# Reordered weight splitting, halved expert loads, a rearranged slot chain and a second output queue in a fused attention, MLP and soft-MoE kernel

### What does this kernel compute?

```python
# q, k, v: (4, 8, 576, 64); mask is causal in blocks of 64
scores = q @ k.T / 8;  attn = softmax(where(block_i >= block_j, scores, -1e9));  x = attn @ v   # (2304, 512)
h = x @ w_in                                                         # (512, 2048)
g = where(h >= 1, h, where(h <= -1, 0, (h + 1) ** 2 / 4))
x = g @ w_out                                                        # (2048, 512)
logits = x @ phi                                                     # (512, 32): 8 experts x 4 slots
d = exp(logits - logits.max(0));  d /= d.sum(0) + 1e-9
slot_input = d.T @ x
slot_out[e] = maximum(slot_input[e] @ w1[e], 0) @ w2[e]              # w1 (8, 512, 1024), w2 (8, 1024, 512)
c = exp(logits - logits.max(1));  c /= c.sum(1) + 1e-9
out = c @ slot_out                                                   # (2304, 512) float32
```

### Which lines change?

- GpSimd subtracts the low part of the first weight tile after the normalising of the fourth phase instead of after that of the second; the three tiles that follow keep their order behind it.
- The first-layer tiles of experts 6 and 7, which lie in four ring buffers of the MLP weights, are loaded in four halves, each when its ring buffer has been read, and not both after the last MLP step.
- In the slots' chain VectorE copies the logits (now rows 96 to 127 of the sum) before the totals and beside ScalarE's exponential, which covers 96 rows; the turning takes all 128 rows. The multiplication of the slot sums by the reciprocal totals is gone: the selection matrix of the next matmul is multiplied instead, while the slot sums are still being computed.
- The output has 18 buffers in place of six. Every fourth tile (7 of the 24 transfers) is sent from ScalarE's queue, and the others from SyncE's.

```diff
+        sel_tot = place("sel_tot", [P, SLOTS])
...
-        NO = 6
-        o_sb = [place(f"o_sb{i}", [P, DM], F32, c_at + 2048 * i) for i in range(NO)]
+        o_sb = [place(f"o_sb{i}", [P, DM], F32, tile_at[8] + 2048 * i) for i in range(NT - 2)]
+        o_sb += [place(f"o_sb{i}", [P, DM], F32, c_at + 2048 * (i + 2 - NT)) for i in range(NT - 2, NT)]
...
+        pool_split_at = {PRO_PHASES + f: f for f in range(POOL_SPLITS)}
...
+        out_on_act = lambda k: k % 4 == 0
...
 def sp_program():
-                    elif n < 8:
-                        sp.wait_ge(s_y, Y_USED(MLP_STEPS - 1))
...
+            def load_half(f):
+
+                n, half = divmod(f - STREAM[-N_RING], 2)
+                w = DC * EF // 2
+                sp.wait_ge(s_y, Y_USED(FF * last + f))
+                sp.dma_start(w1_sb[6 + n][:].rearrange("p c n -> p (c n)")[:, w * half:w * half + w],
+                             w1[6 + n].rearrange("(p c) n -> p (c n)", p=P)[:, w * half:w * half + w]
+                             ).then_inc(s_e[6 + n], 16)
...
+                if t - second_tick(FF * last) in [2 * f for f in STREAM[-N_RING:-1]]:
+                    load_half((t - second_tick(FF * last)) // 2)
...
-            for n in (6, 7):
-                load_expert(n)
             load_rest(9)
+            load_half(STREAM[-1])
...
             for k in range(NT):
+                if out_on_act(k):
+                    continue
...
 def pe_program():
             def side_turn_d(u):
                 b = bank_of["turn_d", u]
                 pe.wait_ge(s_lg, u + 1)
+                pe.wait_ge(s_d, u + 1)
...
-                    mm = pe.transpose(bank[:, b, 64 * j:64 * j + 64], exp_all[0:64, P * j:P * j + P],
-                                      ident[0:64, 0:64])
+                    mm = pe.transpose(bank[:, b, P * j:P * j + P], exp_all[:, P * j:P * j + P], ident[:])
...
             pe.wait_ge(s_slotin, 1)
+            pe.wait_ge(s_acc, UNITS)
             pe.wait_ge(s_diag, DIAG_PICK)
             for c in range(DC):
-                mm = pe.matmul(bank[:, 6, SLOTS * c:SLOTS * c + SLOTS], slot_in[:, c:DM:DC], sel_sum[0:ROWS, 0, :],
+                mm = pe.matmul(bank[:, 6, SLOTS * c:SLOTS * c + SLOTS], slot_acc[:, c:DM:DC], sel_tot[0:ROWS, :],
                                start=True, stop=True)
...
 def act_program():
-                act.activation(exp_all[:, :], bank[:, bank_of["sum", u], 0:U], ACT.Exp, bias=col(c_neg), scale=1.0,
-                               accum_out=col(c_sum)).then_inc(s_d, 1)
+                act.activation(exp_all[0:ROWS, :], bank[0:ROWS, bank_of["sum", u], 0:U], ACT.Exp,
+                               bias=small[0:ROWS, c_neg:c_neg + 1], scale=1.0,
+                               accum_out=small[0:ROWS, c_sum:c_sum + 1]).then_inc(s_d, 1)
...
-                if k >= NO:
-                    act.wait_ge(s_out[k % NO], OUT_DONE(k - NO))
-                act.activation(o_sb[k % NO][:], bank[:, k % 4, :], ACT.Copy).then_inc(s_oa, 1)
+                act.activation(o_sb[k][:], bank[:, k % 4, :], ACT.Copy).then_inc(s_oa, 1)
+                if out_on_act(k):
+                    act.wait_ge(s_oa, k // 2 + 1)
+                    for here, there in rows_of(k):
+                        act.dma_start(out[there, :], o_sb[k][here, :]).then_inc(s_out, 16)
...
 def dve_program():
                 dve.tensor_scalar(col(c_neg), col(new), -1.0, None, ALU.mult).then_inc(s_lmax, 1)
+                if u:
+                    dve.wait_ge(s_dturn, u)
+                dve.tensor_copy(exp_all[ROWS:P, :], bank[ROWS:P, bank_of["sum", u], 0:U]).then_inc(s_lg, 1)
...
             def side_total(u):
...
-                dve.tensor_copy(exp_all[SLOTS:2 * SLOTS, :],
-                                bank[SLOTS:2 * SLOTS, bank_of["sum", u], 0:U]).then_inc(s_lg, 1)
...
+            dve.wait_ge(s_tot, UNITS + 2)
+            dve.wait_ge(s_diag, DIAG_PICK)
+            dve.tensor_scalar(sel_tot[0:ROWS, :], sel_sum[0:ROWS, 0, :], small[0:ROWS, c_tot:c_tot + 1], None,
+                              ALU.mult).then_inc(s_slotin, 1)
             side_slots(last)
-
-            dve.wait_ge(s_tot, UNITS + 2)
-            dve.wait_ge(s_acc, UNITS)
-            dve.tensor_scalar(slot_in[:], slot_acc[:], small[0:ROWS, c_tot:c_tot + 1], None,
-                              ALU.mult).then_inc(s_slotin, 1)
...
-                if k >= NO:
-                    dve.wait_ge(s_out[k % NO], OUT_DONE(k - NO))
-                dve.tensor_copy(o_sb[k % NO][:], bank[:, k % 4, :]).then_inc(s_ov, 1)
+                dve.tensor_copy(o_sb[k][:], bank[:, k % 4, :]).then_inc(s_ov, 1)
...
 def pool_program():
-                if t in split_w_at and split_w_at[t] < POOL_SPLITS:
-                    split_w_lo(split_w_at[t])
+                if t in pool_split_at:
+                    split_w_lo(pool_split_at[t])
```

More of the change, by code:

```diff
@@ L150, in build @@
         so_r = place("so_r", [P, DM], F32R, YT_AT)
-        slot_in = place("slot_in", [ROWS, DM], F32, YT_AT + 2048)
         st_sb = place("st_sb", [P, DC, SLOTS], F32, YT_AT + 4096)
@@ L324, in build @@
         s_o, s_oa, s_ov = sem("s_o"), sem("s_oa"), sem("s_ov")
-        s_out = [sem(f"s_out{i}") for i in range(NO)]
+        s_out = sem("s_out")
         ZERO_SEL, ZERO_ALL = 3, 4
@@ L359, in build @@
         col = lambda n: small[:, n:n + 1]
+        row = lambda n: small[0:ROWS, n:n + 1]
         quarter = col(0)
@@ L380, in drained @@
             if kind == "sum":
-                return s_lg, where[0] + 1
+                return s_tot, where[0] + 1
             if kind == "turn_d":
@@ L388, in rows_of @@
             u, j = divmod(k, NJ)
[L389 to L400, removed]
+            t0, t1 = [S * (2 * (u % 2) + n // 3) + 64 * (3 * (u // 2) + n % 3) for n in (2 * j, 2 * j + 1)]
+            if t1 == t0 + 64:
+                return [(slice(0, P), slice(t0, t0 + P))]
+            return [(slice(0, 64), slice(t0, t0 + 64)), (slice(64, P), slice(t1, t1 + 64))]
+        OUT_COUNT = 16 * sum(len(rows_of(k)) for k in range(NT))
+        out_on_act = lambda k: k % 4 == 0
+        assert STREAM[-N_RING:] == list(range(FF - N_RING, FF)) and len(STREAM) % N_RING == 0
         QUARTERS = [(GROUP, 0), (GROUP + 1, 0)]
@@ L493, in load_rest @@
             def load_rest(n):
+                assert n == 9
                 kind, e = order[n]
@@ L565, in sp_program @@
                     sp.wait_ge(s_ov, k // 2 + 1)
[L566 to L569, removed]
+                for here, there in rows_of(k):
+                    sp.dma_start(out[there, :], o_sb[k][here, :]).then_inc(s_out, 16)
+            sp.wait_ge(s_out, OUT_COUNT)
         def pe_program():
@@ L725, in layer1 @@
                             if n == 0 and c == 0:
-                                pe.wait_ge(s_e[e], 16)
+                                pe.wait_ge(s_e[e], 32 if e >= 6 else 16)
                             mm = pe.matmul(bank[32 * j:32 * j + SLOTS, 2 * g + n, :], st_sb[:, c, :],
@@ L1049, in side_total @@
                     dve.wait_ge(s_alpha, u)
-                    dve.scalar_tensor_tensor(out=col(c_tot), in0=col(c_tot), scalar=col(c_alpha), in1=col(c_sum),
+                    dve.scalar_tensor_tensor(out=row(c_tot), in0=row(c_tot), scalar=row(c_alpha), in1=row(c_sum),
                                              op0=ALU.mult, op1=ALU.add).then_inc(s_tot, 1)
                 else:
-                    dve.tensor_copy(col(c_tot), col(c_sum)).then_inc(s_tot, 1)
-                dve.tensor_copy(exp_all[SLOTS:2 * SLOTS, :],
-                                bank[SLOTS:2 * SLOTS, bank_of["sum", u], 0:U]).then_inc(s_lg, 1)
+                    dve.tensor_copy(row(c_tot), row(c_sum)).then_inc(s_tot, 1)
             def side_turn_d(u):
-                v = bank[:, bank_of["turn_d", u], 0:64 * NJ].rearrange("p (j a s) -> p j a s", j=NJ, a=2)
+                v = bank[:, bank_of["turn_d", u], 0:P * NJ].rearrange("p (j a s) -> p j a s", j=NJ, s=SLOTS)
                 dve.wait_ge(s_dturn, u + 1)
@@ L1062, in side_turn_d @@
                 dve.tensor_copy(d_tok[:], v[:, :, 0, :]).then_inc(s_dtok, 1)
-                dve.tensor_copy(l_tok[:, NJ * u:NJ * u + NJ, :], v[:, :, 1, :]).then_inc(s_dtok, 1)
+                dve.tensor_copy(l_tok[:, NJ * u:NJ * u + NJ, :], v[:, :, ROWS // SLOTS, :]).then_inc(s_dtok, 1)
             def side_slots(u):
@@ L1112, in dve_program @@
             side_turn_d(last)
-            tot = small[:, c_tot:c_tot + 1]
+            tot = small[0:ROWS, c_tot:c_tot + 1]
             dve.wait_ge(s_tot, UNITS)
```

### Where does the old version spend its time?

The page is one execution under the profiler, slowest core; times in us unless marked ns, Lnnn a source line. Parts: engine busy times, 40 slices in busy tenths (PEclk is TensorE's granted clock), DMA queues, the critical chain, the costliest instruction groups (busy, mean ns, idle before and its releaser), DMA issues.

```text
span 672.5 us, 20152 instructions
## 1 busy us (share of the span) xinstructions
PE 611.6 (91%) x8154; PEld 489.1 (73%) x8154; DVE 443.7 (66%) x1288; ACT 276.1 (41%) x913; POOL 169.0 (25%) x385
## 2 busy tenths in 40 slices
PE   3468889899999999999999989999999999987974
PEld 2366778788888788787888878788788988972331
DVE  4848788878778787777676758777785434434223
ACT  5646654544544454333444433353432332220112
POOL 2757233543232333122121313212231000000000
PEclk9999789999999999999999989999999999996997
DMA  8565347686443692345562264642432799657958
GB/s 264 187 213 184 112 142 228 260 285 192 138 157 117 211 287 79 104 125 184 189 216 62 101 193 136 207 164 60 149 114 81 296 431 380 251 204 308 399 217 281
DMA packets 40908, 132.97 MB, mean 198 GB/s; under 512 B 5360, under 2 KB 11504, under 8 KB 39408
## 3 DMA queue, kind: packets, MB, share of 16 engines
q1 hardware_dynamic: 40816, 131.68, 57.3%
HBM read 118.55 MB, written 13.11 MB: 196 GB/s over the span
## 4 chain that ended last, share of the span: by engine, by line
PE 80%; DVE 7%; DMA 4%; issue 4%; ACT 2%; POOL 2%; SPq 1%; DVEq 0%; ACTq 0%
PE banks L634 10%; PE banks L656 10%; PE banks L636 9%; PE banks L657 9%; PE banks L658 9%; PE banks L635 9%; PE banks L610 8%; PE banks L590 6%; DMA w_sb<-w 2%; PE banks L727 2%; POOL prob L1188 2%; DMA out<-o_sb 1%; DVE own L948 1%; DVE other L953 1%; PE banks L714 1%
## 5 line engine op out<-in xcount | busy, mean ns | idle before, releaser
L1188 POOL TENSOR_SCALAR prob<-prob,inv 128x224 f32<-128x224 f32 (+8 forms) x264 | 126.9, 499 | 326.3 <-DVE inv L973 326.3
L634 PE MATMUL banks<-x_hi,w_hi 128*128 128x384 f32 x384 | 135.9, 354 | 2.6 <-issue 1.9
L636 PE MATMUL banks<-x_hi,w_lo 128*128 128x384 f32 x384 | 130.2, 339 | 0.0
L635 PE MATMUL banks<-x_lo,w_hi 128*128 128x384 f32 x384 | 129.7, 338 | 0.0
L998 DVE SCALAR_TENSOR_TENSOR g_full<-g_a 128x384 f32<-128x384 f32 x96 | 55.7, 580 | 96.6 <-ACT g_a L864 96.1
L656 PE MATMUL banks<-w_hi,g_hi 128*128 128x512 f32 x288 | 118.6, 412 | 0.8 <-DVE y_tok L1023 0.8
L842 ACT ACTIVATE prob<-banks,shift 128x224 f32<-128x224 f32 (+8 forms) x264 | 102.0, 404 | 36.4 <-DVE shift L957 32.6
L864 ACT ACTIVATE g_a<-banks,small 128x384 f32<-128x384 f32 x96 | 55.8, 582 | 143.6 <-PE banks L636 143.5
L658 PE MATMUL banks<-w_hi,g_lo 128*128 128x512 f32 x288 | 114.6, 398 | 0.0
L657 PE MATMUL banks<-w_lo,g_hi 128*128 128x512 f32 x288 | 114.6, 398 | 0.0
L610 PEld LDWEIGHTS banks<-prob_t,v_sb 64*64 64x64 f32 x3328 | 62.0, 143 | 37.5 <-issue 37.5
(11 more groups left out here) (101 smaller groups left out, 614.4 us busy)
## 6 DMA issues: line engine op xcount, KB each, us to landing
w_lo<-w_scr SPq DMA_DIRECT2D x40, 512.0 KB, 3.2
w_hi<-w_scr SPq DMA_DIRECT2D x40, 512.0 KB, 4.6
w_sb<-w SPq DMA_DIRECT2D x9, 2048.0 KB, 12.3
qk_sb<-qk SPq DMA_DIRECT2D x32, 384.0 KB, 5.3
w_sb<-w SPq DMA_DIRECT2D x21, 512.0 KB, 9.4
v_sb<-v SPq DMA_DIRECT2D x48, 192.0 KB, 4.1
v_sb<-v SPq DMA_DIRECT2D x32, 288.0 KB, 4.4
w_raw<-w_mlp SPq DMA_DIRECT2D x16, 512.0 KB, 4.9
```

The lines of the kernel that those rows point to most:

```text
L634: pe.matmul(o, wh, xh, start=(c == 0), stop=False)
L635: pe.matmul(o, wh, xl, start=False, stop=False)
L636: mm = pe.matmul(o, wl, xh, start=False, stop=(c == DC - 1))
L1188: pool.tensor_scalar(v_, v_, inv[:, s, hd, n:n + 1], 1.0, ALU.mult, ALU.mult).then_inc(s_norm, 1)
```

### How long did it take before?

| | |
|---|---|
| time, median of 3 runs | 672.75 us (671.63 to 672.77) |
| the profiled execution's own time | 673.82 us |
| its span in the profile | 672.5 us |
| TensorE matmul busy | 611.6 us (91%) |
| VectorE busy | 443.7 us (66%) |
| ScalarE busy | 276.1 us (41%) |
| GpSimd busy | 169.0 us (25%) |
| DMA | 132.97 MB, mean 198 GB/s |
| chain that ended last | TensorE 80%, VectorE 7%, DMA 4%, issue 4%, ScalarE 2%, GpSimd 2% |

### What was expected?

The prediction took the loop as bound by TensorE, with three stretches outside it touched, each with another bound. The sum 2.6 + 1.6 + 1.0 = 5.2 us took 672.75 to 667.5 us, range 664.5 to 670.8 us.

### What happened to the run time?

The kernel now needs 1.4% less time.

| | before | after |
|---|---|---|
| time, median | 672.76 us (671.63 to 675.87) | 664.13 us (661.69 to 665.06) |
| ratio | | 0.986, 95% interval 0.9833 to 0.9886 |
| span in the profile | 672.5 us | 663.1 us |

The change saves 8.6 us by the medians and 9.4 us by the ratio. The direction was right; the size was not.

A forecast was written before the change was run, and what follows sets the result against it.

The forecast's parts named there:

- The prologue: Before the first MLP step: VectorE's delay of about 2.8 us beside GpSimd's first weight subtraction falls out; 2.6 us stays.
- The slots' chain: Slots' chain: loses the logits copy (0.55 us), the scaling (0.48 us) and some 0.6 us of hand-overs; 1.6 us.
- The output: Output stage: DMA engines 0.93 to 0.96 busy, so buffer number does not matter; 1.0 us allowed for an earlier full queue.
- The ring halves: Ahead of the second-layer loads: earlier halves bring nothing by themselves, since transfers there have already run dry.

### Why the forecast had the direction and not the size

The kernel became 8.6 us faster (672.76 to 664.13 us; ratio 0.986, 0.9833 to 0.9886). The main cause is the rearranged slots' chain: alone it gives a ratio of 0.9918 (0.9896 to 0.9939), or 5.5 us of 672.4. The greater part of that does not lie after the last unit, where the diff seems to act, but between the MLP steps of the six units, 0 to 5, in which the kernel works through the tokens: with the copy moved for units 0 to 4 alone (and the turning with 128 rows), but the copy and the scaling after the last unit left as they were, the ratio was 0.9953 (0.993 to 0.9976), or 3.2 us. The forecast fell short by 3.4 us.

- **The prologue, forecast 2.6 us: right.** The forecast read that VectorE's exchanges of maxima are held up while GpSimd subtracts the first weight tile, and that the delay falls out when the subtraction moves. Four exchanges beside it had taken 3.98 us, 3.34 of them in one exchange; now they take 0.98 us, and the first MLP matmul starts 3.3 us earlier. In all six profiles with the subtraction in its old place the four took 3.97 to 4.12 us. With this part alone the first MLP matmul started 2.7 us earlier, and the time came to 0.9961 of the one before, which is 2.6 us less. The exchanges read two operands from SBUF, and the VectorE work that meets the subtractions now (transposes with one operand, and subtractions with one operand in PSUM) is not slowed. The Trainium skill (SBUF — State Buffer, section "Who interferes with whom") states that a VectorE instruction with two SBUF inputs contends with a GpSimd instruction that reads SBUF, and that one with at most one SBUF input, outside the modes that use two ports, does not. By that rule the trace agrees on the subtraction, and on GpSimd's scaling of queries (beside it the VectorE instruction behind the exchanges, with two SBUF inputs, took 0.60 us after the change, against 0.17 us before, without it). Beside GpSimd's normalising, which reads SBUF too, the four exchanges lose only 0.24 us (0.98 against 0.74).
- **The slots' chain, forecast 1.6 us: the step that failed.** The forecast priced the copy and the scaling once, after the last unit. There it was nearly right: the stretch from the last unit to the experts' first layer went from 14.90 to 13.07 us with the whole change. But the copy is part of a routine that runs for every unit. For units 0 to 4 it stands between the MLP steps, and the forecast put its gain there at nothing: it counted only stretches outside the dense TensorE loop as touched, and took the loop as bound by TensorE. From 156 to 530 us of the kernel before TensorE was busy for 369.5 of 373.9 us, and still it waited. The attention's product with v writes a PSUM bank that had held the summed logits, and so it waited until VectorE had copied them, which VectorE did only after ScalarE's exponentials and the totals. Without that wait (0.42 us in unit 2, to the end of the copy) the product starts at once. Units 1 to 5 took 442.3 to 443.7 us in the four profiled kernels with the old order of the copy, and 439.5 to 440.0 us in the four with the new one, whether the rest of the change was there or not.
- **Where in the loop.** The steps, taken from the start of one ScalarE gate instruction to the next, differ between the kernel before and the one changed in the loop alone at fixed places. In units 2 and 4 the step with the product is 0.49 us shorter (7.64 to 7.15 and 6.83 to 6.33). In unit 3 it falls from 10.96 to 8.87 us: 0.6 us of idle time, and the rest a stretch at 1.2 GHz that followed the longer idle time. Of the three other profiles with the old order one had 10.97 and two had 9.45 us in that step, so that part of the gain comes in some executions only. The step in which the logits are turned is 0.2 to 0.3 us shorter in each of units 1 to 5 (4.72 to 4.50 or 4.52 in units 2, 4 and 5). So the wait for the copy is worth 1.6 us, the clock behind it 1.5 us where it fell, and the turning 1.1 us; together that is 4.2 us, against 4.1 us by the lengths of units 1 to 5.
- **The turning.** It went from 64 to 128 rows, which makes each of its matmuls longer (223 to 272 ns) and yet the step shorter. Before, TensorE's weight loads sat idle 1.8 us in five places ahead of the 64-row loads, for nothing that the profile shows; with 128 rows it is 0.6 us. The Trainium skill (TensorEngine Tiling (Array Packing), section "Key Properties") says that a change of tiling mode drains TensorE. By that rule the trace agrees: the idle time stands where the loads change from 128 to 64 rows. No run changed the rows alone, so that they are the reason for the 1.1 us is not shown.
- **The output, forecast 1.0 us: no gain that can be measured.** With the output changed alone the ratio was 0.9989 (0.9969 to 1.0008). The last copy out of PSUM was over 9 us before the end instead of 3 us, but the DMA engines were 0.96 to 1.02 busy from 650 to 658 us, and the stretch kept its length: 17.74 us against 17.69. The argument that the number of buffers does not matter while the DMA engines are this busy held; the 1.0 us allowed beside it had no row behind it.
- **The ring halves, forecast nothing: right.** Alone they gave 0.9996 (0.9978 to 1.0013). The DMA engines ran dry before the second-layer loads either way, since these wait for the first layer.
- **The sum.** The four parts alone give 0.39%, 0.82%, 0.11% and 0.04%, together 1.36%; the whole change gives 1.40% (1.14 to 1.67%). No interplay of the parts shows beyond the intervals.

### What carries over to other kernels?

Before a routine's saving is priced, list every place where it runs: a copy that costs 0.55 us once behind the last unit was also in the way between the matmuls of the loop, and moving it with the turning gained 3.2 of 5.5 us there. A share of 99% on the busiest engine is an average; the waits of that engine, by line and releaser, tell what else holds it, and a PSUM bank that unrelated work takes in turn can make it wait for data that it never reads, as here for 0.42 us. When buffers seem to be what an output waits for, look at the share of the DMA engines first.

### What did the runs show of the hardware?

One small VectorE instruction was held through five GpSimd instructions in a row, not through one: in the kernel before an exchange of maxima, four of which take 0.74 us with GpSimd idle, began at 22.52 us and ended at 25.86 us, while four GpSimd subtractions ran from 22.60 to 25.36 us and a scaling of 0.51 us behind them to 25.84 us. The two exchanges ahead of it and the one behind it took about 0.2 us each.

The clock behind an idle stretch varied between executions and hides or adds to the gains in any single profile. The stretch from the first layer to the output took 39.6 to 41.9 us over the eight profiles, without regard to the change: with the loop's edits alone, which leave it untouched, it took 41.75 us, and with the whole chain 39.60. In the windows from 2 to 4 us and from 4 to 6 us behind the first layer's first matmul, the kernel before had its clock back:

```profile
616.66:618.66 2.00, 2.00 (x16) 0.44 (x12) 1.75 (x4) 0.11 (x1) 0.00 (x0) 0.59 0.00 0
618.66:620.66 2.00, 2.00 (x24) 0.55 (x20) 0.20 (x1) 0.00 (x0) 0.00 (x0) 1.00 0.50 106
```

The kernel after still stood at 0.50 and 0.62 in the windows at the same distance, 605.45 to 609.45 us, and its stretch was 41.91 us against 40.15. The same holds over all eight profiles: where the full clock was back 3.4 to 3.7 us behind that first matmul, the stretch took 39.6 to 40.2 us (three profiles), and where it was back after 4.5 to 5.5 us, 41.0 to 41.9 us (five profiles). What decides the time of its return no run shows.
